# Two sets of attention tiles in alternation on TensorE, in an attention and two-MLP kernel

### What is the reference?

```python
# q, k, v: (4 batches, 8 heads, 576 positions, 64), float32
scores = q @ k.T / 8
rel = pos[:, None] - pos[None, :]
mask_local   = (rel >= 0) & (rel < 32)                     # heads 0 to 3
mask_strided = (rel >= 0) & (pos_q % 32 == pos_k % 32)     # heads 4 to 7
attn = softmax(where(mask, scores, -1e9));  y = attn @ v   # -> x: (4, 576, 512)
# first MLP, token mix with the previous token, then
#   sigmoid(xr @ w_r) * (relu(xk @ w_k)**2 @ w_v)
# second MLP: h = relu(x @ w_in); three-tap convolution, sigmoid gate, @ w_out
```

### Which lines change?

Tiles form two sets: local tiles 0 to 4 and 5 to 8, strided tiles 0 to 5 and 6 to 10. In the second set the two heads of a pair swap places: scores of head hh land on PSUM partitions 32 * (hh ^ 1), so V, the transposed probabilities and the values' contraction are on these partitions too. Each set has its own banks, for scores BS and BS + 1, for values BO + pair and BS + pair. TensorE takes a tile of each set in turn. V is loaded with one DMA per set where there was one, the copies out of PSUM are made per set, and the waits are made to fit: values wait for the maxima of the whole step, since they use the banks of the scores, and the first scores of a step wait for the copies of the step before. Local values get one more group of four matmuls (6 + 5 in place of 10). At h = 0 each of the two local blocks is one set.

```diff
+    SET_L, SET_S = -(-TILES_L // 2), -(-TILES_S // 2)
+    VL_A, VL_B = 1 + SET_L, 1 + TILES_L - SET_L
-    FIRST = ((LOC, 0, 5), (LOC, 5, 4), (STR, 0, TILES_S))
+    FIRST = ((LOC, 0, SET_L), (LOC, SET_L, TILES_L - SET_L), (STR, 0, TILES_S))
...
-    VL_DMAS = HG
-    VS_DMAS = THREE * HG
+    VL_DMAS = 2 * HG
+    VS_DMAS = 2 * THREE * HG
...
-            vl = sb("vl", [P, 1 + S // Q, D], stack=att)
+            vl = sb("vl", [P, 2, VL_A + VL_B, D], stack=att)
...
+        def split_of(kind):
+            return SET_L if kind == LOC else SET_S
+        def set_of(kind, tile):
+            n = split_of(kind)
+            return (1, tile - n) if tile >= n else (0, tile)
+        def group_of(hh, which):
+            return hh ^ which
+        def side_by_side(kind, first, tiles):
+            return sorted(range(first, first + tiles), key=lambda t: set_of(kind, t)[::-1])
         def scores_of(h, i, a):
+            kind, first, _ = blocks(h)[i]
             w = width(h, i)
-            bank, at = divmod(a, BANK // w) if h else (i % 2, a)
-            return ps[:, BS + bank, w * at:w * (at + 1)]
+            which, at = set_of(kind, first + a)
+            return ps[:, BS + which, w * at:w * (at + 1)]
+        def values_bank(pair, which):
+            return (BS if which else BO) + pair
...
             for hh in range(HG):
-                s = v[b, hh].rearrange("(i t) d -> t i d", t=Q)[:, TILES_L * c:TILES_L * (c + 1)]
-                eng.dma_start(vl[Q * hh:Q * hh + Q, 1 + TILES_L * c:1 + TILES_L * (c + 1)], s)\
-                    .then_inc(vl_loaded[c] if b or c else vl_first, 16)
+                s = v[b, hh].rearrange("(i t) d -> t i d", t=Q)
+                for which, n in enumerate((VL_A, VL_B)):
+                    t0 = TILES_L * c - 1 + (SET_L if which else 0)
+                    skip = 1 if t0 < 0 else 0
+                    p0, at = Q * group_of(hh, which), VL_A if which else 0
+                    eng.dma_start(vl[p0:p0 + Q, c, at + skip:at + n], s[:, t0 + skip:t0 + n])\
+                        .then_inc(vl_loaded[c] if b or c else vl_first, 16)
...
                 for x in range(THREE):
                     n = len(range(x, STRIDE, THREE))
-                    p0 = Q * hh + JH * x
-                    eng.dma_start(vs[p0:p0 + JH, c, 0:n], s[:, x::THREE])\
-                        .then_inc(vs_loaded[c] if b or c else vs_first, 16)
+                    for which, (t0, t1) in enumerate(((0, SET_S), (SET_S, n))):
+                        p0 = Q * group_of(hh, which) + JH * x
+                        eng.dma_start(vs[p0:p0 + JH, c, t0:t1], s[:, x + THREE * t0:x + THREE * (t1 - 1) + 1:THREE])\
+                            .then_inc(vs_loaded[c] if b or c else vs_first, 16)
...
# TensorE, scores
-                wait(pe, maxed, tiles_at(h, i) if h else tiles_at(0, max(i - 1, 0)))
+                wait(pe, maxed, tiles_at(h, i) if h or kind == STR else 0)
+                if i == 0:
+                    wait(pe, o_copied, block_at(h))
+                if n == block_at(1):
+                    wait(pe, first_copied, 2)
...
-                for a in range(tiles):
-                    tile = first + a
+                for tile in side_by_side(kind, first, tiles):
                     for hh in range(HG):
...
+                        to = Q * group_of(hh, set_of(kind, tile)[0])
...
-                        mm = nc.tensor.matmul(scores_of(h, i, a)[Q * hh:Q * hh + Q],
+                        mm = nc.tensor.matmul(scores_of(h, i, tile - first)[to:to + Q],
                                               qT[on, q0:q0 + Q], keys, start=True, stop=True)
...
# TensorE, values
-                wait(pe, o_copied, n)
-                if n == block_at(1):
-                    wait(pe, first_copied, 1)
+                wait(pe, maxed, tiles_at(h + 1))
+                if n != block_at(0, 1):
+                    wait(pe, o_copied, n)
...
-                    order = [*range(-1, tiles, 2), *range(0, tiles, 2)]
-                    for a in order:
+                    steps = []
+                    for which in range(2):
+                        t0, t1 = (SET_L, TILES_L) if which else (0, SET_L)
+                        t0, t1 = max(t0, first), min(t1, first + tiles)
+                        order = [*range(-1, t1 - t0, 2), *range(0, t1 - t0, 2)] if t0 < t1 else []
+                        steps += [(at, which, a, t0, t1 - t0, a == order[-1]) for at, a in enumerate(order)]
+                    for at, which, a, t0, many, end in sorted(steps):
...
+                            g = group_of(hh, which)
+                            on = slice(Q * g, Q * g + Q)
+                            mm = nc.tensor.matmul(ps[D * x:D * x + D, values_bank(pair, which), o0:o0 + Q * (k1 - k0)],
...
-                    for a in range(tiles):
-                        nq = JH * residues(first + a)
-                        o0 = JH * THREE * a
+                    order = side_by_side(kind, first, tiles)
+                    for two in (order[n:n + 2] for n in range(0, tiles, 2)):
                         for k in range(1 + c):
+                            for tile in two:
+                                which, at = set_of(kind, tile)
...
# ScalarE, first half
-            src, dst = strided_out(0, PAIRS + 1, ps[:, BO + 1])
-            nc.scalar.copy(dst, src).then_inc(first_copied, 1)
+            for which in range(2):
+                src, dst = strided_out(0, (PAIRS - 1,), which)
+                nc.scalar.copy(dst, src).then_inc(first_copied, 1)
...
# VectorE, copy_out
+                for which in range(2):
+                    t0, t1 = (split_of(kind), TILES_L if kind == LOC else TILES_S) if which else (0, split_of(kind))
+                    if max(t0, first) >= min(t1, first + tiles):
+                        continue
...
+                    copied = nc.vector.tensor_copy(dst, src)
+                copied.then_inc(o_copied, 1)
```

More of the change, by code:

```diff
@@ L260, in of_slot, with strided_out @@
             return [i for i, at in enumerate(PLAN) if at[step] == slot]
[L262 to L268, removed]
+        def strided_out(c, pairs, which):
+            r0, r1 = (THREE * SET_S, STRIDE) if which else (0, THREE * SET_S)
+            bank = values_bank(0, which)
+            src = ps[:, bank + pairs[0]:bank + pairs[-1] + 1, 0:JH * (r1 - r0)].rearrange("p a (r j) -> p a r j", j=JH)
+            dst = xT[:, PAIRS + pairs[0]:PAIRS + pairs[-1] + 1, 1:1 + S].rearrange("p a (j r) -> p a r j", r=STRIDE)
+            return src, dst[:, :, r0:r1, JH * c:JH * c + JH]
         block = ctx.enter_context(nc.Block())
@@ L518, in values @@
                 wait(pe, p_turned, n + 1)
-                wait(pe, o_copied, n)
-                if n == block_at(1):
-                    wait(pe, first_copied, 1)
+                wait(pe, maxed, tiles_at(h + 1))
+                if n != block_at(0, 1):
+                    wait(pe, o_copied, n)
                 p = n % 2
                 if kind == LOC:
-                    order = [*range(-1, tiles, 2), *range(0, tiles, 2)]
-                    for a in order:
-                        k0, k1 = max(2 * a + 1, 0), min(2 * a + 3, 2 * tiles)
-                        o0 = Q * max(a, 0)
+                    steps = []
[5 more added lines that the diff above has]
+                    for at, which, a, t0, many, end in sorted(steps):
+                        k0, k1 = max(2 * a + 1, 0), min(2 * a + 3, 2 * many)
+                        o0, p0 = Q * max(a, 0), 2 * Q * (t0 - first)
@@ L530, in values @@
                         for hh in range(HG):
                             pair, x = divmod(hh, 2)
[L532 to L535, removed]
-                else:
-                    for a in range(tiles):
-                        nq = JH * residues(first + a)
-                        o0 = JH * THREE * a
+                            g = group_of(hh, which)
@@ new lines, in values @@
+                            on = slice(Q * g, Q * g + Q)
+                            mm = nc.tensor.matmul(ps[D * x:D * x + D, values_bank(pair, which), o0:o0 + Q * (k1 - k0)],
+                                                  vl[on, c, (VL_A if which else 0) + a + 1],
+                                                  pt[on, p, p0 + Q * k0:p0 + Q * k1], start=(at == 0), stop=end)
+                else:
+                    order = side_by_side(kind, first, tiles)
+                    for two in (order[n:n + 2] for n in range(0, tiles, 2)):
@@ L540, in values @@
                         for k in range(1 + c):
[L541 to L547, removed]
+                            for tile in two:
+                                which, at = set_of(kind, tile)
+                                nq = JH * residues(tile)
+                                o0 = JH * THREE * at
+                                for hh in range(HG):
+                                    pair, x = divmod(hh, 2)
+                                    g = group_of(hh, which)
```

(22 more changed lines are left out.)

### What does the profiler show before the change?

One profiled execution on the slowest core, in us unless ns is written; L12 is line 12 of the kernel. 1 busy time (PEld: TensorE's weight loads), 2 busy tenths in 40 slices (PEclk: granted clock), 3 DMA queues, 4 the chain that ended last, 5 costly groups with the idle time before them and its releaser, 6 DMA issues.

```text
span 548.3 us, 15024 instructions
## 1 busy us (share of the span) xinstructions
PE 529.1 (97%) x6114; PEld 486.0 (89%) x6114; DVE 324.3 (59%) x798; ACT 284.0 (52%) x774; POOL 133.7 (24%) x157
## 2 busy tenths in 40 slices
PE   8858999999999999999999999999999999999997
PEld 4546899999999999999999999996998799889976
DVE  5762696756656664756656553996188118806920
ACT  4347829559259187096394450482275127516720
POOL 8036994204004023022023286700000000000000
PEclk9979999999999999999999999999999999999999
DMA  9758423223234143143102405201300130010011
GB/s 213 124 135 216 73 78 64 59 69 65 46 77 73 29 91 65 23 103 75 45 3 101 185 21 176 88 1 39 124 1 1 57 124 0 0 70 7 0 38 57
DMA packets 99442, 38.65 MB, mean 70 GB/s; under 512 B 92596, under 2 KB 92616, under 8 KB 99380
## 3 DMA queue, kind: packets, MB, share of 16 engines
q1 hardware_dynamic: 94484, 29.55, 22.9%
q0 software_dynamic: 2496, 7.66, 4.2%
q10 hardware_dynamic: 2400, 0.59, 0.6%
HBM read 28.33 MB, written 9.44 MB: 69 GB/s over the span
## 4 chain that ended last, share of the span: by engine, by line
PE 80%; SPq 6%; DVE 5%; ACT 2%; issue 2%; POOL 2%; DMA 2%; ACTq 0%
PE ps L700 16%; PE ps L690 14%; PE ps L588 9%; PE ps L589 8%; PE ps L590 8%; PE ps L639 6%; PE ps L640 6%; PE ps L641 6%; SPq L285 5%; PE ps L500 2%; PE ps L545 2%; DVE cbuf L1134 2%; PE ps L533 1%; DMA wv_raw<-in_moe_w_v_dram 1%; DVE wb_hi L1018 1%
## 5 line engine op out<-in xcount | busy, mean ns | idle before, releaser
L439 POOL TENSOR_TENSOR k_lo<-k,k_hi 128x288 fp32r<-128x288 f32 x64 | 60.0, 944 | 179.1 <-ACT k_hi L753 179.0
L1134 DVE SCALAR_TENSOR_TENSOR cbuf<-hbuf,cols_c,cbuf 128x576 f32<-128x576 f32 x64 | 56.4, 883 | 61.1 <-ACT cbuf L843 59.9
L639 PE MATMUL ps<-k_hi,wb_hi 128*128 128x288 f32 x256 | 75.8, 296 | 0.4 <-POOL wb_lo L431 0.4
L640 PE MATMUL ps<-k_lo,wb_hi 128*128 128x288 f32 x256 | 75.5, 295 | 0.0
L641 PE MATMUL ps<-k_hi,wb_lo 128*128 128x288 f32 x256 | 75.4, 295 | 0.0
L588 PE MATMUL ps<-xk_hi,wa_hi 128*128 128x288 f32 x224 | 67.1, 299 | 0.5 <-issue 0.5
L589 PE MATMUL ps<-xk_lo,wa_hi 128*128 128x288 f32 x224 | 66.1, 295 | 0.0
L590 PE MATMUL ps<-xk_hi,wa_lo 128*128 128x288 f32 x224 | 66.1, 295 | 0.0
L700 PE MATMUL ps<-wb_hi,g_hi 128*128 128x512 f32 x144 | 57.8, 401 | 1.2 <-DVE g_lo L1149 1.0
L700 PE MATMUL ps<-wb_hi,g_lo 128*128 128x512 f32 x144 | 56.9, 395 | 0.0
L700 PE MATMUL ps<-wb_lo,g_hi 128*128 128x512 f32 x144 | 56.6, 393 | 0.0
(11 more groups left out here) (107 smaller groups left out, 1217.2 us busy)
## 6 DMA issues: line engine op xcount, KB each, us to landing
x2d<-x2s SPq DMA_DIRECT2D x8, 576.0 KB, 3.1
x2raw<-x2d SPq DMA_DIRECT2D x4, 1152.0 KB, 5.5
out_dram<-ob SPq DMA_DIRECT2D x16, 256.0 KB, 2.0
raw<-in_q_dram SPq DMA_DIRECT2D x112, 36.0 KB, 2.0
raw<-in_k_dram SPq DMA_DIRECT2D x112, 36.0 KB, 2.0
vl<-in_v_dram SPq DMA_DIRECT2D x32, 72.0 KB, 2.1
wk_raw<-in_moe_w_k_dram SPq DMA_DIRECT2D x4, 512.0 KB, 9.6
wv_raw<-in_moe_w_v_dram POOLq DMA_DIRECT2D x4, 512.0 KB, 8.2
```

The costliest lines, as they stand in the source:

```text
L439: nc.gpsimd.tensor_tensor(k2_lo[:, m], k2[:, m % K2RING], k2_hi[:, m].bitcast(F32), ALU.subtract).then_inc(k2_done, 1)
L639: nc.tensor.matmul(dst, wb_hi[:, f, cols], k2_hi[:, f, :], start=(f == 0), stop=False)
L640: nc.tensor.matmul(dst, wb_hi[:, f, cols], k2_lo[:, f, :], start=False, stop=False)
L1134: nc.vector.scalar_tensor_tensor(out=c, in0=h[:, o:o + S], scalar=conv[:, o, m:m + 1], in1=c, op0=ALU.mult, op1=ALU.add).then_inc(conv_ste ...
```

### What were the times without the change?

| | |
|---|---|
| three runs | 551.88, 554.48, 555.55 us; median 554.48 |
| profiled execution | 550.11 us, span 548.3 us |
| mean granted TensorE clock | 0.993 of full speed |
| busy PE, weight loads, DVE, ACT, POOL | 97%, 89%, 59%, 52%, 24% of the span |
| PE and weight-load instructions | 6114 each |
| instruction queue q8 | 43 packets, 0.70 MB |

### Faster or slower?

Run time went down by 1.3%.

| | before | after |
|---|---|---|
| runs | 551.88 to 555.55, median 554.09 (4) | 544.69 to 547.48, median 546.18 us (4) |
| ratio after/before, 95% interval | | 0.9865 [0.9827, 0.9902] |
| profiled execution, span | 550.11, 548.3 | 546.28, 544.5 us |
| mean granted TensorE clock of it | 0.993 | 0.984 |

One run of before is added to the three shown. The changed kernel is 1.35% faster, 7.9 us by the medians and 3.8 by the two profiled executions.

The account below looks back on a forecast made before the run. TensorE was taken to bound from about 65 to 340 us, DMA issues and landings before that. Gain 10.6 - 1.0 (starving) - 1.0 (start) = 8.6 us; 554.5 - 8.6 = 546 us, range 540 to 556.

Parts of the forecast that it names:

- The sets run together: TensorE's attention blocks: eight matmuls start where four had, shortening all but narrow strided scores; full overlap, chance 0.66.
- Rivals 1: Attention blocks: only scores or only values overlap, or both partly; 549 or 553 us, range 548 to 554, chance 0.18.
- 2 (557): Rival for the attention blocks: the two sets don't run together at all, nothing is gained; 557 us, chance 0.10.
- The rule of the Trainium skill: TensorE weight loads overlap matmuls in flight only in another row group; by it no gain, some 557 us.
- The rate of 8.8 ns a pair: TensorE's attention blocks, h = 2 to 7: every pair at 8.8 ns instead of 13.8 or 14.7, gaining 10.6 us.
- Starving, -1.0: TensorE's three long bursts: one stands still for instructions not yet fetched, so 1.0 us of the gain is lost.
- The start, +1.0: SP's queue before raw k for h = 1: four more V local DMAs cost 1.0 us, bounds 0 and 2.2.
- its wait of 23.39 us hides 7 us more: POOL at the start: 24 V strided issues instead of 12 (7.07 us) are hidden by its wait for raw k.
- what TensorE saves before 64.49 isn't: TensorE before 64.49 us, h = 0 and 1: savings are not on the path, so nothing is counted.
- SP in the steps: SP's DMA issues take 32.8 us a step against TensorE's 36.9; cost 0, up to 3 if cover fails.
- Rival 3: SP's queue in the steps becomes the bound if a V DMA takes over 0.53 us; 562 us, chance 0.06.
- The rest: New waits, PSUM copies going from 17 to 32, and ScalarE's second copy at the start: cost nothing.

Follow-up runs that it names:

- e4: Changed kernel, but the second set's heads keep their partitions (no swap); sets, banks, turns, DMAs and waits stay: 553.72 us, 0.9996 of the kernel before.
- e6: Changed kernel with the swap but without turns: TensorE works off the first set, then the second, in scores and values: 551.61 us, 0.9948 of before.
- e2: Changed kernel with six of ten warming matmuls replaced by 78 tiny ones, shifting later TensorE instructions by 144: 543.33 us, 0.9819 of before.
- e3: Kernel before with three of ten warming matmuls replaced by 35 tiny ones, shifting later TensorE instructions by 64: 551.81 us, 0.9957 of before.
- e12: Changed kernel with three of ten warming matmuls replaced by 35 tiny ones, shifting later TensorE instructions by 64: 546.99 us, 0.9879 of before.
- e1: The changed kernel run again, not edited: 546.34 us, 0.9862 of the kernel before.
- e5: The kernel before run again, not edited, for a second trace: 551.42 us (one execution).
- e9: Kernel before with only POOL's first twelve strided V loads cut in two (24 issues): 551.19 us, 0.9951 of before.
- e10: Kernel before with only SP's first four local V loads cut in two (8 issues): 553.52 us, 0.9998 of before.
- e8: Kernel before with every V DMA cut in two, as the change does, and nothing else: 551.25 us, 0.9965 of before.

### Why the prediction came out

Predicted 546.0, measured 546.18. The mechanism was right. That the number is met so nearly is luck: the gain on TensorE was put 3.3 us too high, and the two losses that I took off, for starving and for the start, hardly showed in the medians.

1. *The sets run together.* Right: eight started where four had, and every block is shorter except the narrow scores, as foretold. Rivals 1 (one kind of block only) and 2 (557) fall. The rule of the Trainium skill that stood beside it (TensorE: Matmul & The Clock Gate, Part 3, The mechanism), by which only loads in another row group overlap the matmuls in flight, doesn't agree with this trace: four parts of each 64-row range work at once, and the measurement decides. I had also read the rule too narrowly: the same section of the Trainium skill names a background weight buffer as a second way for a load to go ahead, and the trace doesn't show which way these loads take. e4 shows that the place on the array decides, and e6 that the order must alternate.

2. *The rate of 8.8 ns a pair.* This step failed in size. With an entry and exit of 0.15 us as before, local scores are at (0.90 - 0.15) / 72 = 10.4 ns; values at (1.90 - 1.02) / 88 = 10.0. Term by term:

| | predicted | measured |
|---|---|---|
| local scores, six | 2.2 | 6 x 0.24 = 1.4 |
| strided scores c = 1, three | 1.3 | 3 x (1.36 - 1.04) = 1.0 |
| local values, six | 2.4 | 6 x 0.23 = 1.4 |
| strided values, c = 0, three | 1.6 | 3 x 0.38 = 1.1 |
| strided values, c = 1, three, none standing still | 3.1 | 3 x 0.79 = 2.4 |
| sum | 10.6 | 7.3 |

The narrow scores' rate isn't the issue's alone: 88 pairs 32 wide still take 0.89 us, 88 pairs 64 wide 1.04. The 32-pair run at 7.8 ns shows that eight parts can do better, and the slower pace behind it that something feeds them too slowly. Instructions running out would look like that; no run tested it.

3. *Starving, -1.0.* The reading was right, that bursts stand still for instructions (e2, e3, e12). By the chains it costs 2.0 more than before: 0.8 and 2.4 us over a free burst's length now, 1.2 then. By the shifts of place it costs nearly the same in both kernels: 554.63 - 551.81 = 2.8 us before, 546.34 - 543.33 = 3.0 after (each with some 2 us of uncertainty). What the chain leaves out is the clock. Windows of all engines around the second standstill of the changed kernel (third figure from the right: the granted clock):

```profile
213.60:216.10 2.50, 0.29 (x19) 0.13 (x9) 0.00 (x0) 0.00 (x0) 0.00 (x0) 1.00 0.17 36
217.10:220.50 3.40, 3.40 (x16) 3.40 (x15) 3.33 (x8) 0.43 (x1) 0.00 (x0) 0.50 0.18 40
221.00:224.00 3.00, 3.00 (x25) 3.00 (x25) 1.85 (x4) 0.08 (x1) 0.00 (x0) 1.00 0.15 33
```

A standstill of 2.21 us, and then 3.4 us at half clock (the 1.2 GHz level): 16 matmuls, where 3.0 us at full clock do 25; 1.5 to 1.7 us lost. Such stretches of 3.4 or 6.8 us follow the standstill in the profiles of e2, e4 and e6 to e12 too, but not in e1, e5 or the one of before. e3 has one at 144.8 with no standstill before it, so the standstill isn't its only cause. Still, a kernel with standstills costs more in most executions than in the one I costed it from. That is the likely reason for the 550.11: it was an execution without this stretch. It also had none in w_r's product, which took 8.03 us there and 9.72 in e5 (551.42). An execution of the kernel before near its median was not profiled, so this isn't shown. My choice to start from the median and not from it was right by luck, since 0.8% was all that I knew of the difference.

4. *The start, +1.0.* It didn't show, and the reasoning failed in two steps. The first is "its wait of 23.39 us hides 7 us more": true of POOL's time, but it left out what spreading POOL's loads does to the transfers of other queues. In the kernel before, that alone gains 2.6 us (e9), while the four DMAs on SP that I had costed cost nothing that is measured (e10). In the changed kernel little of this gain is seen. POOL issues w_r when raw k has landed: at 35.61, 36.62, 35.03 and 36.26 us in the profiles of the changed kernel (the first, e1, e2, e12), at 36.23, 36.48 and 36.46 in those of before (the first, e5, e3), and at 34.31 and 34.46 in e8 and e9. The landing of 35.3 in the first profile was under the 36 to 38 foretold, that of e1, about 36.3, within. No run had the changed kernel with POOL's loads whole.

The second step is "what TensorE saves before 64.49 isn't" on the path. In the profile that I read it wasn't; in others it is. From e5, the kernel before (L576 is w_r's product there, L545 strided values):

```profile
53.64 9.72 PE ps L576 x32
63.36 2.73 PE ps L545 x176
```

A stretch of half clock makes w_r's product 9.72 us long here (8.03 in the first profile), the strided values of h = 1 come behind it, and w_v's product starts at 65.97 though POOL had done its part at 64.75: 1.2 us late. The changed kernel has the same stretch in three of its four profiles (the first, e1, e12), but its block is 1.91 us, and w_v's product is only 0.5 late (64.36 after 63.90 in the first, 64.94 after 64.48 in e1, 65.81 after 65.37 in e12). So where the stretch falls there, the alternation saves some 0.8 us more, a term that my sum puts at nothing.

5. *SP in the steps.* Right. Rival 3 falls: from its store at 81.17 to the next at 115.17 a step takes SP 34.0 us, foretold 32.8, within TensorE's 36.9. In the steps VectorE never waits for raw; its only such wait is at the start, 2.1 us up to 35.35.

6. *The rest.* Right: TensorE's idle time outside the two standstills is 0.6 us in the steps.

The sum in the measured terms, by medians: blocks 7.3, standstills with their clock about -0.2, and the start, which makes up the rest of 7.9 to 8.5, about 1; the 0.8 of point 4 would be the most of it, if the stretch is as frequent as in the profiles. In the kernel before the cut of POOL's loads gave 2.6. Why the changed kernel would keep less is open: its w_v product starts at 64.36 (64.94 in e1), before at 64.49 (65.97 in e5, 66.64 in e3), so single executions differ there by more than what is asked, and each difference of medians is uncertain by 1 to 2 us. Between the two profiled executions it comes out: 7.3 - 2.0 - 1.7 + 0.1 = 3.7 of 3.8.

### What carries over to other kernels?

Small matmuls in different row and column ranges of the array run beside each other if they come in turn; having the places without the turns, or the turns without the places, gives a fifth of it (in e6 1.5 of the 7.3 us of the blocks) or nothing. Before costing an edit of DMAs at nothing because the issuing engine has slack, ask whose transfers run at the same time: cutting and spreading POOL's loads was worth 2.6 us by itself in the kernel before, though in the changed kernel little of it is seen. And look for "issue" inside long bursts: moving a program's TensorE instructions by 64 (before) or 144 (changed) took it out of the steps, for some 3 us, at no work; a shift of 64 in the changed kernel (e12) only moved it and gained nothing. And read more than one execution: a block that is off the path in one profile was on it in the next.

### What did the hardware show?

- One or two TensorE standstills of 0.4 to 2.2 us in a program of 12,000 instructions, at places fixed to a period of 256 instructions, in bursts of 352; foretold for e12 and found.
- After such a standstill, in ten of the thirteen profiles that have one, 3.4 or 6.8 us at half clock; 3.4 us of it cost 1.5 to 1.7, as much again as the idle time.
- Eight tiles of 32 or 64 rows, of four heads in two sets, at work at once, at 10 ns a pair where four gave 14, and a first run of 32 at 7.8.
- The same bytes of V in 24 instead of 12 POOL loads: w_k's landing at 8.4 us instead of 9.6, raw k 1.8 earlier, the kernel 2.6 faster.
